# An attention chunk cut into two steps of 64 tokens from the first chunk on, its first dots moved to TensorE, and the first unit's orders rewritten

## The edit

All chunks take two steps of 64 tokens, so the scores of one have half the elements, its state moves on twice (`mid` and `state` on VectorE, `decay` and `halfway` on ScalarE), and the powers of the decay are made for 64 tokens alone, once. For the first four chunks the dots (the sum over channels of r, u and k, per head) become products on TensorE: GpSimd multiplies r by k in the layout with channels first, TensorE multiplies that by a block of u, ScalarE copies 8 columns out, and GpSimd scales v by them; before, GpSimd multiplied twice, VectorE summed and ScalarE scaled v in 8 steps. The r of these chunks is no longer loaded in the layout with tokens first, and the odd heads' v is. Chunks 4, 5 and 6 are now all made in the second half of the first unit; the old order had chunk 4 ahead of `mm2` and chunk 5 within it. The products that only filled time (`filler`) are gone, and the first unit's orders of all engines and loads are others. The `PLAN` lists stay. The diff is cut: old lists and most removed lines are left out.

```diff
-BORROWED = {m: i == 1 and u > 0 for u, c in enumerate(CHUNKS_IN) for i, m in enumerate(c)}
+BORROWED = {m: i == (1 if u else 0) for u, c in enumerate(CHUNKS_IN) for i, m in enumerate(c)}
 ...
 PE_FIRST = [
 ...
+    ("by_token",), ("scores", 0), ("warm", 1), ("dots", 0), ("kv", 0), ("scores", 1), ("recalled", 0), ("y", 0),
+    ("dots", 1), ("kv", 1), ("scores", 2), ("xt", 0), ("dots", 2), ("recalled", 1), ("y", 1), ("kv", 2),
+    ("scores", 3), ("xt", 1), ("dots", 3), ("recalled", 2), ("y", 2), ("kv", 3), ("mean_part", 0), ("xt", 2),
+    ("recalled", 3), ("y", 3), ("mean_part", 1), ("xt", 3), ("mean_part", 2), ("head", 0), ("head", 1), ("head", 2),
+    ("mm1", 2), ("mm1", 3), ("mm1", 4), ("mm1", 5), ("mm1", 6), ("mm2", 0), ("mm1", 7), ("mm2", 1), ("mm2", 2),
+    ("mm2", 3), ("mm2", 4), ("mm2", 5), ("scores", 4), ("kv", 4), ("mm2", 6, 7), ("recalled", 4), ("y", 4),
+    ("ffn1", 0), ("means", 1), ("ffn1", 1), ("scores", 5), ("kv", 5), ("xt", 4), ("ffn1", 2), ("ffn1", 3),
+    ("ffn2", 0), ("recalled", 5), ("scores", 6), ("y", 5), ("kv", 6), ("ffn2", 1), ("ffn2", 2), ("ffn1", 4),
+    ("means", 2), ("ffn1", 5), ("xt", 5), ("ffn2", 3), ("total", 0), ("ffn1", 6), ("ffn2", 4), ("ffn1", 7),
+    ("ffn2", 5), ("ffn1", 8), ("total", 1), ("ffn2", 6), ("ffn1", 9), ("recalled", 6), ("scores", 7), ("y", 6),
+    ("kv", 7), ("ffn2", 7), ("ffn2", 8), ("ffn1", 10), ("ffn1", 11), ("xt", 6), ("ffn2", 9), ("ffn2", 10, 11)]
 ...
 ACT_FIRST = [
 ...
+    ("powers",), ("powkt",), ("c", 0), ("halfway", 0), ("decay", 1), ("c", 1), ("gains",), ("halfway", 1),
+    ("decay", 2), ("xh", 0), ("c", 2), ("halfway", 2), ("xh", 1), ("w_hi", 0), ("c", 3), ("decay", 3), ("halfway", 3),
+    ("xh", 2), ("w_hi", 1), ("xh", 3), ("w_hi", 2), ("mean", 0), ("relu", 0), ("relu", 1), ("sig", 0), ("relu", 2),
+    ("sig", 1), ("hi", 0), ("relu", 3), ("sig", 2), ("relu", 4), ("sig", 3), ("hi", 1), ("w_hi", 3), ("hi", 2),
+    ("sig", 4), ("table",), ("hi", 3), ("relu", 5), ("relu", 6), ("sig", 5), ("hi", 4), ("w_hi", 4), ("relu", 7),
+    ("decay", 4), ("hi", 5), ("sig", 6), ("sig", 7), ("hi", 6), ("hi", 7), ("w_hi", 5), ("weigh", 1), ("x2_hi", 0),
+    ("x2_hi", 1), ("x2_hi", 2), ("halfway", 4), ("fhi", 0), ("decay", 5), ("mean", 1), ("fhi", 1), ("x2", 0),
+    ("xh", 4), ("x2", 1), ("x2", 2), ("weigh", 2), ("fhi", 2), ("fhi", 3), ("sum_hi", 0), ("w_hi", 6), ("w_hi", 7),
+    ("mean", 2), ("xh", 5), ("fhi", 4), ("fhi", 5), ("w_hi", 8), ("square", 0), ("fhi", 6), ("square", 1),
+    ("square", 2), ("halfway", 6), ("fhi", 7), ("sum_hi", 1), ("w_hi", 9), ("fhi", 8), ("root",), ("decay", 7),
+    ("fhi", 9), ("fhi", 10), ("fhi", 11), ("xh", 6), ("halfway", 7)]
 ...
 DVE_FIRST = [
 ...
+    ("scale", 0), ("scale", 1), ("masked", 0), ("mid", 0), ("scale", 2), ("state", 0), ("masked", 1), ("x_sum", 0),
+    ("mid", 1), ("scale", 3), ("state", 1), ("masked", 2), ("x_sum", 1), ("mid", 2), ("x_low", 0), ("state", 2),
+    ("x_low", 1), ("masked", 3), ("x_sum", 2), ("mid", 3), ("w_low", 0, 1), ("x_sum", 3), ("w_low", 0, 0),
+    ("state", 3), ("x_low", 2), ("x_low", 3), ("w_low", 1), ("w_low", 2), ("conv", 0), ("conv", 1), ("gated", 0),
+    ("conv", 2), ("gated", 1), ("low", 0), ("conv", 3), ("gated", 2), ("conv", 4), ("low", 1), ("gated", 3),
+    ("centre", 0), ("low", 2), ("gated", 4), ("conv", 5), ("low", 3), ("w_low", 3), ("gated", 5), ("conv", 6),
+    ("low", 4), ("conv", 7), ("low", 5), ("gated", 6), ("gated", 7), ("scale", 4), ("low", 6), ("low", 7),
+    ("dots", 4), ("w_low", 4), ("masked", 4), ("mid", 4), ("x2_low", 0), ("x2_low", 1), ("weigh", 1), ("x2_low", 2),
+    ("x_sum", 4), ("dots", 5), ("state", 4), ("scale", 5), ("w_low", 5), ("flow", 0), ("mid", 5), ("flow", 1),
+    ("centre", 1), ("masked", 5), ("x_low", 4), ("scale", 6), ("flow", 2), ("flow", 3), ("x_sum", 5), ("w_low", 6),
+    ("sum_low", 0), ("weigh", 2), ("scale", 7), ("w_low", 7), ("centre", 2), ("x_low", 5), ("flow", 4),
+    ("off_mean", 0), ("off_mean", 1), ("flow", 5), ("w_low", 8), ("off_mean", 2), ("flow", 6), ("mid", 6),
+    ("state", 6), ("masked", 6), ("sum_low", 1), ("flow", 7), ("flow", 8), ("variance",), ("dots", 6), ("w_low", 9),
+    ("newton",), ("x_sum", 6), ("flow", 9), ("flow", 10), ("flow", 11), ("scaled", 0), ("mid", 7), ("result", 0),
+    ("x_low", 6), ("scaled", 1), ("scaled", 2), ("result", 1), ("state", 7), ("dots", 7), ("result", 2),
+    ("masked", 7)]
 ...
 POOL_FIRST = [
 ...
+    ("rk_t", 0), ("kd", 0), ("rk_t", 1), ("kd", 1), ("cv", 0), ("rk_t", 2), ("kd", 2), ("cv", 1), ("rk_t", 3),
+    ("kd", 3), ("cv", 2), ("cv", 3), ("rk", 4), ("kd", 4), ("rk", 5), ("ruk", 4), ("kd", 5), ("pad",), ("ruk", 5),
+    ("cv", 4), ("sums", 0), ("rk", 6), ("kd", 6), ("cv", 5), ("sums", 1), ("rk", 7), ("kd", 7), ("ruk", 6), ("cv", 6),
 ...
 SP_FIRST = [
 ...
+    ("small", "w"), ("load_t", 0), ("small", "const"), ("load_n", 0), ("load_t", 1), ("load_t", 2), ("load_n", 1),
+    ("load_v", 0), ("small", "g"), ("load_t", 3), ("load_v", 1), ("load_n", 2), ("load_w", "in0"), ("load_v", 2),
+    ("load_n", 3), ("load_w", "c1_0"), ("small", "cw"), ("load_v", 3), ("load_w", "in1"), ("load_w", "out0"),
+    ("load_w", "out1"), ("load_w", "c2_0"), ("loads", 4), ("loads", 5), ("load_w", "c1_2"), ("small", "u"),
+    ("load_w", "c2_1"), ("load_w", "c1_1"), ("loads", 6), ("load_w", "c2_2"), ("loads", 7), ("loads", 8),
+    ("results", 1), ("results", 2), ("results", 0)]
 ...
+        def y_pair(m):
+
+            first = 2 * (m % 2) if m < AHEAD else 1 - BORROWED[m]
+            return att_hid[:, first:first + 2, :]
+
+
+        def kv_ps(m, half):
 
             if m < AHEAD:
-                return (*att_ps, acc[1]) if m % 2 == 0 else (*hid, acc[0], acc[1])
-            return (*att_ps, att_ps[0])
+                return acc[1 + half][:, m % 2 * NP * D:(m % 2 + 1) * NP * D]
+            return sc_pair[:, half, KV_AT:KV_AT + NP * D]
+
+        c_ps = lambda m: y_pair(m)[:, 0, NP * D:NP * D + H]
+        xt_ps = lambda m: acc[0] if m < AHEAD and m % 2 else att_ps[2]
 ...
             def load_n(m):
-                sp.dma_start(raw_n_of(m)[:, :, :], rkv_n[m]).then_inc(
+                first = 1 if m < AHEAD else 0
+                sp.dma_start(raw_n_of(m)[:, first:, :], rkv_n[m, :, first:, :]).then_inc(
                     ld_first[m][1] if m < AHEAD else ld_n[m % 2], 16)
 ...
             def scores(m):
 ...
+                        for half, t in enumerate(halves):
+                            last = mm(sc_pair[halves[half ^ q], q, hp * HALF:(hp + 1) * HALF], rk_of(m)[rows, 1, hp, t],
+                                      rk_of(m)[rows, 0, hp, t], start=True, stop=True)
 ...
+            def dots(m):
+
+                pe.wait_ge(pool_both, m + 1)
+                if m == 0:
+                    pe.wait_ge(pool_uw, 1)
+                if m >= 2:
+                    pe.wait_ge(dve_x, m - 1)
+                for hp in range(NP):
+                    last = mm(c_ps(m)[:, 2 * hp:2 * hp + 2], rk_both[m % 2][0:ROWS, hp, :], uw[0:ROWS, hp, :],
+                              start=True, stop=True)
+                last.then_inc(pe_dots, 1)
+
 ...
             def kv(m):
 ...
+                        for half, t in enumerate(halves):
+                            last = mm(kv_ps(m, half)[64 * q:64 * q + D, hp * D:(hp + 1) * D],
+                                      raw_n_of(m)[t, 1, cols], v_of(m)[t, cols], start=True, stop=True)
 ...
             def recalled(m):
 ...
-                hid_read(BORROWED[m])
-                at_work["y"][BORROWED[m]] = m
+                if m == 0:
+                    pe.wait_ge(act_set, 1)
+                if m < AHEAD:
+                    pe.wait_ge(act_c, m + 1)
+                else:
+                    hid_read(BORROWED[m])
+                    if m < CH:
+                        pe.wait_ge(act_cm, at_work["means"])
+                    at_work["y"][BORROWED[m]] = m
 ...
+            def c_out(m):
+                act.wait_ge(pe_dots, m + 1)
+                copy(c_first[:, m, :], c_ps(m)).then_inc(act_c, 1)
 
             def decay(m, half=0):
 
                 if m % CH == 0 and half == 0:
                     return
-                w_over = w_far if m < CH else w_half
-                old, behind = state_of(m, half), state_of(m + 1) if m < CH else state_of(m, half + 1)
+                old, behind = state_of(m, half), state_of(m, half + 1)
                 state_there(act, *(m, 0) if half else (m - 1,))
                 recalled_before(act, m)
                 for hp in range(NP):
-                    last = copy(behind[0:ROWS, hp, :], old[0:ROWS, hp, :], scale=w_over[0:ROWS, hp:hp + 1])
+                    last = copy(behind[0:ROWS, hp, :], old[0:ROWS, hp, :], scale=w_half[0:ROWS, hp:hp + 1])
 ...
+                x = rk_of(m)[0:ROWS, :, :, :].rearrange("p a h (j t) -> p (a h) j t", j=2)
+                by = powrk[0:ROWS, :, :, :].rearrange("p a h t -> p (a h) t").unsqueeze(2).to_broadcast(
+                    [ROWS, 2 * NP, 2, HALF])
```

(147 more changed lines are left out.)

239 lines of the change are left out of this document (73 added, 166 removed), and 12 rows, old and new, of tables (PE_FIRST, POOL_FIRST).

## What the kernel has to compute

```python
# attention, for each token t
cur = np.einsum('bhd,bhe->bhde', u[None] * kt, vt)
y[:, :, t] = np.einsum('bhd,bhde->bhe', rt, state + cur)
state = w[None, :, :, None] * state + np.einsum('bhd,bhe->bhde', kt, vt)
# first layer
h = np.maximum(x @ w_in, 0.0)            # then conv over 3 tokens with conv_w
gate = 1.0 / (1.0 + np.exp(-conv_out))
x = h * gate @ w_out
# second layer
xn = (x - mu) / np.sqrt(var + 1e-06) * g_ln
out = x + np.maximum(xn @ w_ch1, 0.0) @ w_ch2
```

## Where the time went without the edit

| | |
|---|---|
| median of 3 runs | 605.89 us (605.52 to 606.2) |
| profiled execution: its own time, its span | 606.24 us, 604.3 us |
| busy: TensorE, VectorE, ScalarE, GpSimd | 592.9, 398.6, 303.8, 134.0 us |
| TensorE busy in 0 to 15, 15 to 30, 30 to 45, 45 to 60 us | 12.59, 13.48, 13.71, 13.75 of 15 us each |
| VectorE busy in the same stretches | 8.78, 12.90, 14.62, 14.78 of 15 us each |
| TensorE busy in 95 to 150 us | 54.97 of 55 us |
| share of the chain that ended last: TensorE, VectorE, DMA | 89%, 7%, 1% |

### One profiled run, no edit

The page is one execution under the profiler, slowest core; times in us unless marked ns, Lnnn a source line. Parts: engine busy times, 40 slices in busy tenths (PEclk is TensorE's granted clock), DMA queues, the critical chain, the costliest instruction groups (busy, mean ns, idle before and its releaser), DMA issues.

```text
span 604.3 us, 13035 instructions
## 1 busy us (share of the span) xinstructions
PE 592.9 (98%) x5356; PEld 539.6 (89%) x5356; DVE 398.6 (66%) x647; ACT 303.8 (50%) x654; POOL 134.0 (22%) x145
## 2 busy tenths in 40 slices
PE   8899999999999999999999999999999999999997
PEld 4678889999999999999999899999899999999996
DVE  5899988698454895545974549955469644485334
ACT  3888654485442574342854316753238443284421
POOL 5720163101521303510025123044100230000200
PEclk9999999999999999999999999999999999999999
DMA  8954140212212213021022212130210200000001
GB/s 267 293 199 175 31 157 2 78 46 77 78 31 86 85 37 109 9 78 46 2 78 77 62 54 85 44 111 0 78 46 2 78 1 1 16 31 1 1 1 44
DMA packets 14506, 40.74 MB, mean 67 GB/s; under 512 B 2160, under 2 KB 7408, under 8 KB 14448
## 3 DMA queue, kind: packets, MB, share of 16 engines
q1 hardware_dynamic: 14448, 39.91, 20.6%
HBM read 35.18 MB, written 4.72 MB: 66 GB/s over the span
## 4 chain that ended last, share of the span: by engine, by line
PE 89%; DVE 7%; DMA 1%; issue 1%; ACT 1%; SPq 0%; POOL 0%; DVEq 0%; ACTq 0%; POOLq 0%
PE acc L484 14%; PE att_hid L484 14%; PE acc L486 13%; PE acc L485 13%; PE att_hid L485 13%; PE att_hid L486 13%; PE att_hid L558 2%; PE sc_ps L504 1%; PE att_hid L584 1%; DMA const<-consts 1%; PE sc_ps L524 1%; DVE w_lo L1016 1%; PE att_hid L617 1%; DVE conv_sb L1113 1%; DVE conv_sb L1115 1%
## 5 line engine op out<-in xcount | busy, mean ns | idle before, releaser
L484 PE MATMUL acc<-ring_hi,w_hi 128*128 128x440 f32 (+1 forms) x420 | 154.4, 368 | 1.0 <-issue 0.7
L486 PE MATMUL acc<-ring_hi,w_lo 128*128 128x440 f32 (+1 forms) x420 | 151.6, 361 | 0.0
L485 PE MATMUL acc<-ring_lo,w_hi 128*128 128x440 f32 (+1 forms) x420 | 151.5, 361 | 0.0
L1163 DVE SCALAR_TENSOR_TENSOR ring_lo<-att_hid,ring_hi 128x440 fp32r<-128x440 f32 (+1 forms) x84 | 51.2, 613 | 110.4 <-ACT ring_hi L852 110.0
L852 ACT ACTIVATE ring_hi<-att_hid 128x440 fp32r<-128x440 f32 (+1 forms) x84 | 44.7, 533 | 115.6 <-PE att_hid L486 115.6
L484 PE MATMUL att_hid<-x_hi,w_hi 128*128 128x440 f32 (+1 forms) x252 | 94.2, 374 | 0.1
L485 PE MATMUL att_hid<-x_lo,w_hi 128*128 128x440 f32 (+1 forms) x252 | 91.6, 363 | 0.0
L486 PE MATMUL att_hid<-x_hi,w_lo 128*128 128x440 f32 (+1 forms) x252 | 91.2, 362 | 0.0
L484 PEld LDWEIGHTS acc<-ring_hi,w_hi 128*128 128x128 f32 x420 | 78.9, 188 | 6.6 <-issue 1.3
L485 PEld LDWEIGHTS acc<-ring_lo,w_hi 128*128 128x128 f32 x420 | 78.9, 188 | 5.3 <-issue 0.9
L486 PEld LDWEIGHTS acc<-ring_hi,w_lo 128*128 128x128 f32 x420 | 78.8, 188 | 5.0
(11 more groups left out here) (166 smaller groups left out, 946.3 us busy)
## 6 DMA issues: line engine op xcount, KB each, us to landing
raw_n<-rkv_n SPq DMA_DIRECT2D x22, 576.0 KB, 3.9
rk<-rk_t SPq DMA_DIRECT2D x22, 448.0 KB, 4.2
w_raw<-weights SPq DMA_DIRECT2D x10, 768.0 KB, 7.7
out<-x SPq DMA_DIRECT2D x18, 220.0 KB, 2.2
v_turned<-v_odd SPq DMA_DIRECT2D x18, 96.0 KB, 4.0
first_raw_n<-rkv_n SPq DMA_DIRECT2D x2, 576.0 KB, 12.2
first_rk<-rk_t SPq DMA_DIRECT2D x2, 448.0 KB, 9.1
out<-x SPq DMA_DIRECT2D x3, 218.0 KB, 2.4
```

The lines of the kernel that those rows point to most:

```text
L484: mm(ps, lh, rh, start=start, stop=False)
L485: mm(ps, lh, rl, start=False, stop=False)
L486: return mm(ps, ll, rh, start=False, stop=stop)
L1163: stt(ring_lo[:, tile % RING, 0:n], hid[f % 2][:, 0:n], 0.0, f32_of(ring_hi[:, tile % RING, 0:n]), ALU.max, ALU.subtract).then_inc(dve_fl, 1)
```

## Forecast, written ahead of the run

The prediction took TensorE as full from the second unit on and VectorE as the limit ahead of the first full product. It summed 605.9 - 5.0 - 1.5 = 599.4 us, with a range of 595.0 to 604.5.

## Timing with the edit

New time over old: 1.0134, so slower.

The changed kernel takes 614.17 us (614.04 to 614.41, 4 runs) against 606.05 us: a ratio of 1.0134, 95% interval 1.0116 to 1.0151. That is 8 us slower, outside the predicted range and on the other side. The profiled execution has 614.04 us and a span of 611.9 us, 7.6 us over the 604.3 of before. These are lines of its page; PEclk is the granted clock of TensorE in tenths, one digit for each of 40 slices of 15.3 us, and the last line counts the packets that carry instructions.

The account below looks back on a forecast made before the run.

Parts of the forecast that it names:

- VectorE is the limit ahead of the first full product: First unit, before the first full product at 32.46 us: VectorE taken as the limit for the four chunks, losing 6.6 us.
- 5.0 us earlier: Start of the first unit: first full product at about 27.5 us instead of 32.46, counting 5.0 of VectorE's 6.6 us.
- 1.5 us behind it: Behind the first full product: 1.5 of 1.85 us saved, from chunk 4's 1.25 us wait and 0.60 us of powers.
- The rival of the prediction: First unit: longer state chain holds first product at 32 us, TensorE waits 2 us later; about 607.5 us; slower had 0.12.

## Afterwards

### Why the prediction was wrong

**The main cause.** TensorE ran out of instructions ahead of its first full product. The change halves the size of the attention products of the first four chunks and makes 560 products out of 356 ahead of the first full one, and TensorE, which the prediction left out of the start, became what ends last there. The first full product starts at 40.05 us in place of 32.46, and that is the whole loss (7.6 us of span; 571.9 against 571.8 us behind it). TensorE stopped three times with nothing to wait for, 3.25 + 0.24 + 2.04 = 5.5 us on the chain of waits, and went on each time 2.6 us after a packet of instructions had begun.

Its granted clock was also at 0.50, which is 1.2 of 2.4 GHz, from 16.6 to 37.1 us, where no slice of the page before is below full. That weighs less than it seems. Two chunks took 12.6 us, and 6.8 us at full clock in a kernel with three large fillers ahead of them. But that kernel, which took 614.38 us, then waited 2.97 us for its next instructions, had half clock behind that, and began its first full product at 39.92 us, 0.13 us earlier.

**The stops are the load of instructions, by all that the runs show.** TensorE went on 2.4 to 2.7 us after a 16 KB packet of instructions began, in each of ten stops in six kernels (the changed one, four variants of it and one of the old). Each of the ten stops comes after 449, 705 or 961 recorded instructions of TensorE, 256 apart, whatever products stand there. So the place moved with the number of products ahead of it: taking out most products with the state, 7 of them (14 as the profile counts) ahead of the first stop, moved that stop 14 of 32 parts on and left no later one, and the first full product came 4.6 us earlier. Cutting two fillers of the old kernel into 62 more products (124 as the profile counts) made a stop there, and cost 2 us. The profile does not name the engine of the packets, but their number goes with TensorE's instructions: 43, 44 and 45 packets for 11042, 11290 and 11695 of them in the old kernel, the old one with cut fillers and the changed one. The packets were late where the DMA engines were full: behind a stop the next packet began 3.9 to 5.7 us later in eight cases with a DMA share of 1.03 or more, and 1.3 and 1.2 us later in the two cases with a share of 0.08 and 0.38. The Trainium skill, in "Runtime: NRT & Kernel Launch", section "Instruction fetch mechanics", says that an engine streams its instructions in blocks of 16 KiB, the next one while it executes the current one, and that the cost of crossing into a block is mostly hidden. The size agrees (0.74 MB in 45 packets), and so does the hiding behind the start, where none of these stops is seen; with the DMA engines full (share 1.03) and products of 64 tokens it was not hidden, 3.25 us.

**The clock fell without a stop, too.** With the weights loaded later it fell to 0.50 after a wait of 1.2 us, ahead of any stop. It came back after 6.8 us in the old kernel without its fillers, whose steps have 128 tokens, and after 20 us in the changed kernel. The Trainium skill, in "TensorE: Matmul & The Clock Gate", section "What's actually happening", says that the throttled state is the default and activity releases it, with levels of 1.2 and 2.4 GHz; both levels are what the rows show.

**"VectorE is the limit ahead of the first full product": this step failed.** The prediction added up what VectorE loses there, 6.6 us, and took 5.0 us off the start for it. VectorE did lose work: a mask took 0.69 us in place of 1.28, and it was busy for 19.7 us up to 40 us, where it had been busy for 23.4 us up to 32 us. That is 3.7 us less, about half of what was added up, and it bought nothing, since TensorE ended last: VectorE waited 4.00 us for it before a single sum. The term "5.0 us earlier" measured 7.6 us later. The prediction priced VectorE's rows and never counted TensorE's products, although the diff shows each loop over `halves` doubling them.

**"1.5 us behind it": zero.** The prediction took this off behind the first full product, for a wait and a set of powers that go; that part of the span stayed as it was (571.9 against 571.8 us). The 1.25 us wait for chunk 4's sum is gone, but TensorE now waits for ScalarE in the first layer (us in total, times, longest, from 40 us on in the changed kernel):

```profile
PE att_hid L477 <- ACT conv_sb L786: 2.3, 3, 1.1
PE sc_ps L520 <- POOL raw_n L1157: 0.5, 1, 0.5
PE att_hid L477 <- DVE raw_n L1013: 0.2, 1, 0.2
```

**The rival of the prediction** had the direction and not the cause. It had the longer chain of the state through VectorE and ScalarE hold the first full product at 32 us, and 2 us of waits behind it, for 607.5 us; the start came at 40.05 us, and nothing was lost behind it. Nor did that chain set the start: with it untouched and only products with the state left out, the first full product came at 35.49 us and the kernel took 611.06 us. The removed fillers were not to blame either: the old kernel without them took 603.91 us, 0.9972 of its time (0.996 to 0.9984).

**What stays open** is how much the late instructions and the half clock would cost alone. No run of the changed kernel kept the clock full through the start and none was free of stops: three fillers ahead of the first stop removed it and gave 614.38 us, since TensorE ran out again for 2.97 us and lost the clock; holding the weights back gave 613.05 us with both long stops still there. The 5.5 us of stops and the 5.8 us that two chunks lost at half clock do not add up: at each of its three stops TensorE had used up its instructions, so a faster clock would have made the stops longer. With the packets as they came, a full clock would have saved half of the 4.1 us between the last stop's end (32.97 us) and the clock's return (37.07 us), about 2 us; that is an estimate, not a run. A kernel with the start's data loaded more slowly or in smaller amounts, to free the load of instructions, was not tried.

### What to carry to other kernels

Before you cut a stage into more and smaller steps to relieve one engine, count the products that TensorE gains, and look at whether the load of its instructions must share full DMA engines in that stage. A gap that says "issue" in the middle of a row of like products, and a granted clock below full in the stretches behind it, are the signs. Price a TensorE product in a start with idle gaps at half clock as well, but do not expect a faster clock to help where the next instructions are late: here it only made the wait longer (2.97 us in place of 2.04). Try a filler before keeping it: taking two out of the old kernel made it 0.3% faster.

### What was not expected of the hardware

The time between two packets of instructions in the start was 6.5 to 8.2 us in the changed kernel (15.8, 22.2, 30.4, 38.2 us), and 6.1 to 8.3 us with the three fillers (15.7, 21.7, 28.3, 36.5), whatever the clock did between.

Two of VectorE's steps of the convolution took twice their time while GpSimd multiplied: at 45.44 and 46.68 us they took 1.32 and 1.45 us, against 0.68 and 0.67 us once GpSimd had finished, and one GpSimd product beside VectorE's splitting of weights took 3.34 us, where the same product took 1.01 us at 160.78 us. A step at 44.71 us took 0.70 us, though GpSimd worked beside it too, so that what decides it is not shown. The new order of the loads had put these GpSimd products there.
